# Two exponentials of each round moved ahead of two PSUM copies in ScalarE's program

**Profiler page.** How to read it: one execution, slowest core, us unless ns; L and a number is a source line. 1 busy time by engine, 2 the same in 40 slices (tenths; PEclk the granted TensorE clock), 3 DMA queues, 4 the chain that set the end, 5 groups by cost and what they waited for, 6 DMA issues and landing times.

```text
span 920.9 us, 18122 instructions
## 1 busy us (share of the span) xinstructions
PE 872.9 (95%) x5276; PEld 702.6 (76%) x5277; DVE 713.0 (77%) x2194; ACT 591.4 (64%) x1331; POOL 657.9 (71%) x634
## 2 busy tenths in 40 slices
PE   5599989999999999999999999999899999999997
PEld 3255858778696877779687886868687898998996
DVE  5999999999999999999999999999914621341211
ACT  3688878788887797788877888876633322332221
POOL 7999999997988899888999889885662421231221
PEclk9999999999999999999999999999999999999999
DMA  7721212231221222122211221111052170116110
GB/s 236 237 60 49 60 44 61 66 114 50 75 57 44 71 61 72 45 71 61 61 56 48 84 60 58 48 38 39 13 167 91 48 240 35 46 50 223 46 57 34
DMA packets 69271, 70.85 MB, mean 77 GB/s; under 512 B 15456, under 2 KB 50560, under 8 KB 69184
## 3 DMA queue, kind: packets, MB, share of 16 engines
q1 hardware_dynamic: 65264, 59.44, 21.5%
q0 software_dynamic: 3920, 10.40, 3.6%
HBM read 59.05 MB, written 10.76 MB: 76 GB/s over the span
## 4 chain that ended last, share of the span: by engine, by line
PE 67%; issue 11%; DVE 10%; POOL 9%; ACT 3%; DMA 0%; SPq 0%; DVEq 0%; POOLq 0%; ACTq 0%
PE m_ps L1550 17%; PE m_ps L1644 11%; PE s_ps L1627 8%; PE m_ps L1524 6%; PE o_ps L1516 6%; PE t_ps L1500 5%; DVE top L1267 4%; PE m_ps L1564 4%; PE s_ps L1483 3%; PE o_ps L1627 3%; PE s_ps L1478 2%; POOL scores L891 2%; DVE upper L1269 2%; PE t_ps L1478 2%; POOL probs L899 1%
## 5 line engine op out<-in xcount | busy, mean ns | idle before, releaser
L891 POOL TENSOR_TENSOR scores<-scores,below 128x576 f32<-128x576 f32 x144 | 182.6, 1292 | 46.8 <-ACT below L1041 46.7
L1550 PE MATMUL m_ps<-xT,w_sb 128*128 128x192 f32 x1152 | 202.5, 329 | 1.6 <-ACT xT L1083 1.6
L1550 PEld LDWEIGHTS m_ps<-xT,w_sb 128*128 128x128 f32 x1152 | 185.4, 190 | 8.1 <-issue 4.9
L1269 DVE MATCH_REPLACE8 upper<-top,upper 128x288 f32<-128x288 f32 x288 | 126.1, 448 | 0.2 <-issue 0.2
L1076 ACT COPY probsT<-t_ps 128x384 f32<-128x384 f32 x240 | 106.5, 491 | 23.7 <-PE t_ps L1500 23.7
L1267 DVE MAX8 top<-upper 128x8 f32<-128x288 f32 x290 | 121.4, 451 | 0.0
L1049 ACT ACTIVATE probs<-scores,shift 128x576 f32<-128x576 f32 x144 | 111.8, 784 | 14.8 <-issue 12.2
L899 POOL TENSOR_SCALAR probs<-probs,inverse 128x576 f32<-128x576 f32 x144 | 105.9, 757 | 10.0 <-DVE inverse L1249 9.8
L1500 PE MATMUL t_ps<-ident,probs 128*128 128x128 f32 x720 | 103.4, 274 | 7.3 <-ACT probsT L1076 6.9
L1500 PEld LDWEIGHTS t_ps<-ident,probs 128*128 128x128 f32 x720 | 85.8, 141 | 32.0 <-ACT probsT L1076 13.7
L1041 ACT ACTIVATE below<-scores,steep_kth 128x576 bf16<-128x576 f32 x144 | 108.1, 778 | 2.2
(11 more groups left out here) (221 smaller groups left out, 1905.0 us busy)
## 6 DMA issues: line engine op xcount, KB each, us to landing
k_sb<-keys_t SPq DMA_DIRECT2D x48, 288.0 KB, 2.6
v_sb<-values SPq DMA_DIRECT2D x48, 256.0 KB, 2.7
raw<-e_w SPq DMA_DIRECT2D x12, 1024.0 KB, 5.8
w_sb<-w SPq DMA_DIRECT2D x3, 1536.0 KB, 9.2
maxout_rows<-x_rows SPq DMA_DIRECT2D x18, 256.0 KB, 2.0
q_sb<-queries_t SPq DMA_DIRECT2D x48, 64.0 KB, 2.5
q_rest<-queries_t SPq DMA_DIRECT2D x96, 16.0 KB, 2.3
v_sb<-values SPq DMA_DIRECT2D x48, 32.0 KB, 2.7
```

The costliest lines, as they stand in the source:

```text
L891: nc.gpsimd.tensor_tensor(scores[:, r % RING, i, :], scores[:, r % RING, i, :], below[:, i, :], ALU.subtract).then_inc(masked_ready, 1)
L1269: nc.vector.match_replace(dst, best, src, LOWEST).then_inc(topk_step, 1)
L1550: ins = nc.tensor.matmul(dst[:, a * BLK:(a + 1) * BLK], w_sb[:, w, c, (first + a) * P:(first + a + 1) * P], xT[:, m % 2, c, b % SPAN * BLK ...
```

**Timings so far.**

| what | value |
|---|---|
| median of 3 runs | 922.51 us |
| profiled execution | 922.59 us, span 920.9 us |
| TensorE busy | 872.9 us (95%) |
| VectorE busy | 713.0 us (77%) |
| ScalarE busy | 591.4 us (64%) |
| GpSimd busy | 657.9 us (71%) |

**Task.**

```python
# attention: batch 4, 8 heads, 576 positions, head size 64
scores = scale * q @ k.T
kth = the 32nd largest score of each row
scores = where(scores >= kth, scores, -1e9)
attn = exp(scores - max);  attn /= attn.sum() + 1e-9
x = attn @ v                                   # 2304 tokens x 512
# maxout layer
h = maximum(maximum(x @ w1, x @ w2), x @ w3)   # 768 wide
x = h @ w_out
# top-1 mixture of 8 experts, 512 -> 1024 -> 512
e = argmax(x @ w_gate + bias[modality])
out = gate * (relu(x @ e_w1[e]) @ e_w2[e])
```

**Modification.** The second and third exponential (of the round whose scores were masked last) get place 3 where they had place 4. ScalarE's program then runs them after the copies of the first maxout place and before the copies of H0 and H1; they stood after those two copies and before the copy of Q2's scores. No instruction is added or removed, and no buffer or wait is changed.

```diff
 THIS_ROUND = {"scalars": 8, "under0": 8, "under1": 9}
-NEXT_ROUND = {"under2": 2, "exp0": 2, "exp1": 4, "exp2": 4}
+NEXT_ROUND = {"under2": 2, "exp0": 2, "exp1": 3, "exp2": 3}
```

**Forecast.** The prediction took TensorE to bound the steady rounds: 5.7 us of stalls per eight rounds over 4.7 periods gives 27 us, less 3 us of spare time leaves 24 us more, so 946 us, range 932 to 958 us.

**Outcome.** Slower: a run takes 3.6% more time than it did.

The changed kernel takes 956.93 us (median of 4 runs, 955.56 to 957.03), where the kernel before took 922.6 us in the same comparison: 34.3 us more, a ratio of 1.0363 with a 95% interval from 1.0348 to 1.0379.

What follows compares the result with a forecast made beforehand.

Steps and rivals of the forecast that it cites:

- The step by which the late copies hold up a full TensorE: In the steady rounds, H2's transposes wait for H0's copy, put off 1.54 us; TensorE has two spare us in a hundred.
- The size of a stall: Before H2's transposes: TensorE arrives at 312.12, H0's copy ends near 313.0, a stall of about 0.95 us.
- How many rounds pay: Six of eight rounds stall, some 5.7 us; in two, ScalarE has no first-place maxout copy and the exponentials fit in.
- The length of the stretch: TensorE fills about 510 us of the rounds, 4.7 periods of eight rounds (about 109 us each): 27 us.
- the give-back: Spare time on TensorE over the rounds takes back perhaps 3 us of the 27 us, leaving 24 us.
- The way to the other side: VectorE sets the round; earlier sums save about 1.5 us per eight rounds, giving 915 us; chance of faster 0.05.

**Why the prediction was right, and where it fell short.**

The way in which the change costs was as predicted. The time lies only 1 us inside the range, as three terms of the sum erred to the same side, and a fourth came out right in part by luck.

- **The main cause of the 34.3 us.** TensorE was full in the rounds (98.1 of 100 us), the transposes of the third and fourth turned block write over the PSUM banks of the first and second, and the change put two exponentials (1.54 us together) ahead of the copies that free them. TensorE's wait for these copies rose from 6.9 to 40.1 us in the profile. With TensorE's middle products moved between the second and the third block, the same early exponentials took 944.58 us and late ones 945.35 us: no cost. The step by which the late copies hold up a full TensorE was right.
- **The size of a stall.** The prediction had 0.95 us for a stalled round, from H0's copy alone (its own times give 313.0 - 312.12 = 0.88 us). The wait before the third block is 0.92 us as measured, but the term left out what a wait costs behind it: the six transposes of the third and fourth block then take 0.92 us where they took 0.66. Three transposes of a single block show 0.22 us of this (0.55 us behind a wait, 0.33 us without one), as the first products after a wait have none before them to overlap with; some 0.04 us is left for the fourth block's wait for the second copy. That makes 1.18 us, and plain rounds measure +1.10 to +1.27. With only the second exponential ahead, the wait before the third block all but vanishes (0.07 us), the 0.27 us behind it stay, and the kernel took 931.03 us.
- **How many rounds pay.** The prediction took two of eight rounds as free, since ScalarE has no maxout copy to make there. One is free (0.00 us). In the other ScalarE waits for GpSimd's masks before each exponential. With the two exponentials ahead in these two rounds alone, TensorE stood 2.2 to 2.5 us in four of the five rounds where ScalarE waits so, and the kernel took 930.34 us, 7.6 us above the kernel before, some 3 us of it in the profiled run by a lower clock. In the changed kernel this round costs next to nothing, since one wait takes the place of another: by the starts of TensorE's products it grew by 0.07 us, as TensorE waited 0.71 us before the third block, and the wait of 0.72 us before the fifth block that the kernel before has there was gone. The round behind it stalls, but grew by 0.41 us only; two waits of TensorE there in the kernel before, 0.30 and 0.15 us, were gone too. So five rounds of eight paid in full, one in part and two nothing: that two would be nearly free came out right, but for one of them by luck, as ScalarE was not free there.
- **The length of the stretch and the give-back.** The prediction took 4.7 periods of eight rounds and took off 3 us for TensorE's spare time. The late rounds, 6 to 45, are five periods, a steady one cost 6.67 us, and nothing was to be taken off beyond it: 5 x 6.67 = 33.4 us, and 34.7 us measured over them. The terms that failed are the stall's size, the count of periods and the give-back; all erred to the low side, which is why 946 became 957.
- **The way to the other side.** A VectorE that is released earlier did not come about. Its waits for the sums went from 14.1 to 41.7 us: the exponentials stand earlier in ScalarE's program, yet in a round that is 1.2 us longer for TensorE, VectorE has time left over and spends it at the sums. In the round where ScalarE did idle, the early exponentials gained nothing either: with them ahead in two rounds of eight alone, that round changed by 0.01 us at most.

TensorE's gap of 0.94 us (in its own rows) at the same place of round after round is the kind that the Trainium skill's Perfetto Trace Analysis, section Optimization Strategy, describes: the same gap repeating on the engine that should be saturated can mean that there is too little SBUF or PSUM for the next tile. This trace agrees in part: two banks take turns, and the late copy is what frees one; no run here had a third bank, and the order alone made the wait come and go. The same page, section Optimizing Scalar/DVE Operations, has the case of a ScalarE that is not saturated and yet causes bubbles on other engines. It is so here: ScalarE was busy 77.8 us of the 100 from 300 to 400 us, and TensorE's transposes waited 40.1 us for its copies over the whole span.

**What to carry to other kernels.**

When two engines hand a pair of buffers back and forth, price a reordering on the one by when the other comes back for the buffer: copy end after the move, minus the time at which the waiting engine reaches its next write, and add what the wait costs behind it, as the first products after it overlap with nothing (0.22 us here). Then see whether the second buffer of the pair waits once more; here that was some 0.04 us. An engine that looks idle at a place in the program may be waiting in order for a third engine; what is put ahead of a copy there brings that wait with it. A cost of this kind has a threshold: half of the delay cost 8 us, all of it 34 us, and all of it nothing where independent work lay between the two uses of the bank.

**What the runs showed of the hardware beyond what was expected.**

A single wait can cost twice. In one round of the kernel with the exponentials ahead in two rounds of eight alone, TensorE stood for 2.53 us, and six maxout products behind it took 2.57 us on the chain. In the changed kernel TensorE stood 1.48 us at the same place, and the same six took 1.41 us:

```profile
356.19 2.57 PE m_ps L1527 x6
```

```profile
370.63 1.41 PE m_ps L1524 x6
```

The clock granted over 355.0 to 358.5 us was 0.55 in the first; in the second it was 1.00 over 369.6 to 373.0 us. The Trainium skill's TensorE: Matmul & The Clock Gate, section Part 1: The HAM clock gate, has TensorE's throttled state as the default, which activity releases; the trace agrees as far as that the clock fell after the engine had stood, and was back at 0.98 over the next 5.5 us. Such a loss did not come in every period. In the first of these kernels, after waits of 2.53 and 2.20 us that ended at 354.92 and 463.37 us the granted clock fell (0.55 over 355.0 to 358.5 us and 0.56 over 464.9 to 468.4 us), and the round and the next together cost 2.8 and 1.9 us. After waits of 2.18 and 2.19 us at the same place it stayed at 1.00, and they cost 0.8 us. What decides between waits so nearly equal stays open.
